# Loads and splits of w_in moved, the routing's by_lo made column by column, table loads moved on TensorE

### What does this kernel compute?

```python
scores = where(mask, scale * q @ k.T, -1e9)        # (4, 8, 576, 64); heads 0-3: window of 32, heads 4-7: window of 128, every 4th
x = softmax(scores) @ v                            # -> (2304, 512)
logits = x @ w_gate + modality_bias[modality_id]   # 8 experts
e_idx = argmax(logits, axis=1)
gate_w = softmax(logits)[arange(N), e_idx]
out[mask_e] = gate_w[mask_e] * (relu(x[mask_e] @ w1[e]) @ w2[e])      # w1[e] 512x1024, w2[e] 1024x512
h = out @ w_in                                     # 512x2048
g = where(h >= 1, h, where(h <= -1, 0, (h + 1) ** 2 / 4))
result = g @ w_out                                 # 2048x512
```

### What was edited?

- The four 1 MB loads of w_in, three of which stood one in each of batches 1 to 3, are issued after the last v.
- GpSimd splits w_in in 16 parts. Eight parts are done around the last batch's stores (four before, four between), and eight in the expert tiles, one after each gather of tiles 2 to 9, in an unrolled piece of the gather loop.
- TensorE reads the table (one wait, five register loads) inside the first expert tile, after the transposes of the next tile's tokens, and no longer ahead of the first transposes.
- by_lo is made by 24 tensor_scalar operations of one column (96x128) each, from a 16-bit row of counts and one number per partition, in place of two tensor_tensor operations of 96x1536.
- VectorE's expert loop runs over the active experts, and no longer over all eight with a test.

```diff
-                load_win(b - 1)
                 next_v(b, 3)
-            load_win(KD - 1)
+            for c in range(KD):
+                load_win(c)
...
+            nc.gpsimd.iota(count16, [[1, P]], base=0, channel_multiplier=0,
+                           allow_small_or_imprecise_dtypes=True).then_inc(cst, 1)
...
-            def win_split(b):
-
-                pool.wait_ge(win_in[b], 16)
-                for i in range(WIN_PARTS):
-                    fs = slice(i * (F2 // WIN_PARTS), (i + 1) * (F2 // WIN_PARTS))
-                    nc.gpsimd.tensor_copy(win_h[:, b, fs], win_raw[:, b, fs]).then_inc(win_hi, 1)
-                    pool.wait_ge(win_hi, b * WIN_PARTS + i + 1)
-                    nc.gpsimd.tensor_tensor(win_l[:, b, fs], win_raw[:, b, fs], win_h[:, b, fs].bitcast(f32), ALU.subtract).then_inc(win_lo, 1)
+            def win_split(n):
+
+                b, i = n // WIN_PARTS, n % WIN_PARTS
+                if i == 0:
+                    pool.wait_ge(win_in[b], 16)
+                fs = slice(i * (F2 // WIN_PARTS), (i + 1) * (F2 // WIN_PARTS))
+                nc.gpsimd.tensor_copy(win_h[:, b, fs], win_raw[:, b, fs]).then_inc(win_hi, 1)
+                pool.wait_ge(win_hi, n + 1)
+                nc.gpsimd.tensor_tensor(win_l[:, b, fs], win_raw[:, b, fs], win_h[:, b, fs].bitcast(f32), ALU.subtract).then_inc(win_lo, 1)
...
-                if b:
-                    win_split(b - 1)
                 if b == B - 1:
-                    win_split(b)
+                    for n in range(WIN_PARTS):
+                        win_split(n)
                 pool.wait_ge(o_ev, HU * b + 4)
...
+                if b == B - 1:
+                    for n in range(WIN_PARTS, WIN_EARLY):
+                        win_split(n)
                 pool.wait_ge(o_ev, HU * (b + 1))
...
+            loop_from = 2 + KD * WIN_PARTS - WIN_EARLY
+            assert loop_from <= NT - 2
+            for number in range(2, loop_from):
+                pool.wait_ge(xtr_done, number + 1)
+                gather_x(sorted_tok[:, number + 1:number + 2])
+                pool.sem_inc(who_in, 1)
+                win_split(WIN_EARLY + number - 2)
             pool.wait_ge(route_done, 1)
             n_tiles = pool.value_load(tbl[0:1, 4 * E:4 * E + 1], min_val=NT - 2, max_val=NT + E - 1)
-            with pool.Fori(2, n_tiles) as i:
+            with pool.Fori(loop_from, n_tiles) as i:
...
-            def tile(t, split):
+            def tile(t, split, between=lambda: None):
...
                 x_transposed(t + 2)
+                between()
                 pe.wait_ge(ht_lo[0], done)
...
-            pe.wait_ge(route_done, 1)
-            n_tiles = pe.value_load(tbl[0:1, 4 * E:4 * E + 1], min_val=NT - 2, max_val=NT + E - 1)
-            n_act = pe.value_load(tbl[0:1, 4 * E + 1:4 * E + 2], min_val=1, max_val=E)
-            tiles0, tiles1, first1 = tiles_of(0), tiles_of(1), first_of(1)
+            table = {}
+
+            def load_table():
+                pe.wait_ge(route_done, 1)
+                table["n_tiles"] = pe.value_load(tbl[0:1, 4 * E:4 * E + 1], min_val=NT - 2, max_val=NT + E - 1)
+                table["n_act"] = pe.value_load(tbl[0:1, 4 * E + 1:4 * E + 2], min_val=1, max_val=E)
+                table["tiles0"], table["tiles1"], table["first1"] = tiles_of(0), tiles_of(1), first_of(1)
+
             x_transposed(1)
-            tile(0, 0)
+            tile(0, 0, load_table)
+            n_tiles, n_act, tiles0, tiles1, first1 = (table[k] for k in ("n_tiles", "n_act", "tiles0", "tiles1", "first1"))
...
-            for c in (slice(0, NR // 2), slice(NR // 2, NR)):
-                nc.vector.tensor_tensor(by_lo[:, c, :], columns[:, c, :], spread(lo_f[:, c], P), ALU.is_equal).then_inc(half_by, 1)
+            for half_ in range(2):
+                for c in range(half_ * (NR // 2), (half_ + 1) * (NR // 2)):
+                    one = nc.vector.tensor_scalar(by_lo[:, c, :], count16, lo_f[:, c:c + 1], None, ALU.is_equal)
+                one.then_inc(half_by, 1)
...
-            with dve.Fori(0, E) as e:
-                tiles = dve.value_load(tbl[0:1, bass.ds(e, 1)], min_val=0, max_val=NT)
-                with dve.If(tiles > 0):
-                    act = dve.value_load(tbl[0:1, bass.ds(e + 3 * E, 1)], min_val=0, max_val=E - 1)
-                    split = dve.snap(act * 4)
-                    first = dve.value_load(tbl[0:1, bass.ds(e + E, 1)], min_val=0, max_val=NT + E - 1)
+            active = dve.value_load(tbl[0:1, 4 * E + 1:4 * E + 2], min_val=1, max_val=E)
+            with dve.Fori(0, active) as a:
+                tiles = dve.value_load(tbl[0:1, bass.ds(a + (6 * E + 3), 1)], min_val=0, max_val=NT)
+                first = dve.value_load(tbl[0:1, bass.ds(a + (7 * E + 3), 1)], min_val=0, max_val=NT + E - 1)
+                split = dve.snap(a * 4)
```

More of the change, by code:

```diff
@@ L60 @@
 WIN_PARTS = 4
+WIN_EARLY = 2 * WIN_PARTS
 XUNITS = 10
@@ L264, in build @@
         far = at(TOKENS, "far", [QP, E], f32)
+        count16 = at(TOKENS, "count16", [QP, P], f16)
         mod_t = at(TOKENS, "mod_t", [NR, QP, 2], i32)
@@ L654, in _ @@
             gather_x(sorted_tok[:, 2:3])
+            loop_from = 2 + KD * WIN_PARTS - WIN_EARLY
[5 more added lines that the diff above has]
+                win_split(WIN_EARLY + number - 2)
             pool.wait_ge(route_done, 1)
             n_tiles = pool.value_load(tbl[0:1, 4 * E:4 * E + 1], min_val=NT - 2, max_val=NT + E - 1)
-            with pool.Fori(2, n_tiles) as i:
-                number = nc.s_assert_within(i, 2, TB - 1, skip_runtime_bounds_check_because="there are at most TB tiles")
+            with pool.Fori(loop_from, n_tiles) as i:
+                number = nc.s_assert_within(i, loop_from, TB - 1, skip_runtime_bounds_check_because="there are at most TB tiles")
                 pool.wait_ge(x_in, number * 16)
@@ L1391, in _ @@
             nc.vector.memset(bank[5], 0.0).then_inc(y_done, 1)
-            dve.wait_ge(cst, 14)
+            dve.wait_ge(cst, 15)
             lg = logits
@@ L1466, in _ @@
             then(nc.vector.reduce_sum(by_active, picked, AX))
-            nc.vector.tensor_copy(tbl[:, 6 * E + 3:8 * E + 3].rearrange("p (k a) -> p k a", k=2), by_active)
+            then(nc.vector.tensor_copy(tbl[:, 6 * E + 3:8 * E + 3].rearrange("p (k a) -> p k a", k=2), by_active))
             then(nc.vector.scalar_tensor_tensor(placed, tf[:, 1, :], float(P), tf[:, 0, :], ALU.mult, ALU.min))
@@ L1514, in _ @@
             w1_low(KD - 1, 0)
-            with dve.Fori(0, E) as e:
-                tiles = dve.value_load(tbl[0:1, bass.ds(e, 1)], min_val=0, max_val=NT)
-                with dve.If(tiles > 0):
-                    act = dve.value_load(tbl[0:1, bass.ds(e + 3 * E, 1)], min_val=0, max_val=E - 1)
-                    split = dve.snap(act * 4)
-                    first = dve.value_load(tbl[0:1, bass.ds(e + E, 1)], min_val=0, max_val=NT + E - 1)
[L1521 to L1526, removed]
+            active = dve.value_load(tbl[0:1, 4 * E + 1:4 * E + 2], min_val=1, max_val=E)
[3 more added lines that the diff above has]
+                split = dve.snap(a * 4)
+                tile(first, split)
+                with dve.If(tiles > 1):
+                    with dve.Fori(1, tiles) as i:
+                        tile(first + i, None)
+                for c in range(KD):
+                    w1_low(c, split + 4)
             def wo_low(c):
```

### Where does the old version spend its time?

One profiled execution on the slowest core, in us unless ns is written; L12 is line 12 of the kernel. 1 busy time (PEld: TensorE's weight loads), 2 busy tenths in 40 slices (PEclk: granted clock), 3 DMA queues, 4 the chain that ended last, 5 costly groups with the idle time before them and its releaser, 6 DMA issues.

```text
span 846.1 us, 15554 instructions
## 1 busy us (share of the span) xinstructions
PE 791.7 (94%) x6042; PEld 682.1 (81%) x6043; DVE 360.1 (43%) x697; ACT 320.4 (38%) x623; POOL 115.6 (14%) x171
## 2 busy tenths in 40 slices
PE   5989993599999999998999999999999999999994
PEld 4868872488888888787988888888888888899993
DVE  3866857622212223425543434333443434353431
ACT  3656541422222224325543433333443334344331
POOL 2063371101101110141000200110011010101001
PEclk9999985699999999999999999999999999999998
DMA  9899934792222214912222422344343233101001
GB/s 175 186 225 237 231 94 119 272 151 37 41 46 50 32 43 110 207 44 63 100 101 104 174 103 100 141 162 138 130 163 127 100 127 114 41 1 38 1 0 38
DMA packets 89918, 92.36 MB, mean 109 GB/s; under 512 B 57776, under 2 KB 63688, under 8 KB 89352
## 3 DMA queue, kind: packets, MB, share of 16 engines
q1 hardware_dynamic: 79048, 71.91, 30.4%
q0 software_dynamic: 5344, 14.69, 8.4%
q10 hardware_dynamic: 5472, 4.99, 1.8%
HBM read 76.61 MB, written 14.96 MB: 108 GB/s over the span
## 4 chain that ended last, share of the span: by engine, by line
PE 89%; DVE 3%; issue 2%; ACT 1%; DMA 1%; DVEq 1%; POOL 0%; SPq 0%; ACTq 0%
PE bank L919 23%; PE bank L921 23%; PE bank L920 23%; PE bank L843 3%; PE bank L821 3%; PE bank L1018 2%; PE bank L1000 2%; PE bank L931 2%; PE bank L805 2%; PE bank L760 1%; PE bank L755 1%; PE bank L905 1%; DMA kn<-in_k 1%; PE bank L1030 1%; PE bank L774 1%
## 5 line engine op out<-in xcount | busy, mean ns | idle before, releaser
L1265 ACT ACTIVATE above<-bank,minus 128x384 f32<-128x384 f32 x96 | 55.8, 582 | 177.8 <-DVE ramp L1550 177.8
L1558 DVE TENSOR_TENSOR ramp<-ramp,above 128x384 f32<-128x384 f32 x96 | 53.6, 558 | 103.5 <-ACT ramp L1266 103.5
L1492 DVE TENSOR_TENSOR hT_l<-bank,hT_h 128x512 fp32r<-128x512 f32 x36 | 24.9, 691 | 141.9 <-ACT hT_h L1181 141.9
L1562 DVE TENSOR_TENSOR g_l<-ramp,g_h 128x384 fp32r<-128x384 f32 x96 | 53.6, 559 | 73.0 <-ACT g_h L1286 73.0
L1550 DVE TENSOR_SCALAR ramp<-bank 128x384 f32<-128x384 f32 x96 | 53.4, 556 | 66.8 <-PE bank L921 66.8
L1286 ACT ACTIVATE g_h<-ramp 128x384 fp32r<-128x384 f32 x96 | 50.4, 525 | 72.4 <-DVE ramp L1558 42.0
L919 PE MATMUL bank<-yT_a,win_h 128*128 128x384 f32 x192 | 65.3, 340 | 2.6 <-DVE yT_a L1543 2.6
L921 PE MATMUL bank<-yT_a,win_l 128*128 128x384 f32 x192 | 65.5, 341 | 0.0
L920 PE MATMUL bank<-yT_a,win_h 128*128 128x384 f32 x192 | 65.2, 340 | 0.0
L921 PE MATMUL bank<-yT_b,win_l 128*128 128x384 f32 x192 | 64.8, 338 | 0.0
L919 PE MATMUL bank<-yT_b,win_h 128*128 128x384 f32 x192 | 64.7, 337 | 0.0
(11 more groups left out here) (236 smaller groups left out, 1623.0 us busy)
## 6 DMA issues: line engine op xcount, KB each, us to landing
sw<-in_moe_w SPq DMA_DIRECT2D x64, 512.0 KB, 5.4
raw<-in_moe_w SPq DMA_DIRECT2D x16, 512.0 KB, 6.3
y_sorted<-y_sb ACTq DMA_DIRECT2D x19, 256.0 KB, 2.5
qn<-in_q SPq DMA_DIRECT2D x32, 144.0 KB, 3.5
kn<-in_k SPq DMA_DIRECT2D x32, 144.0 KB, 3.8
yraw<-y_sorted SPq DMA_DIRECT2D x6, 768.0 KB, 6.6
win_raw<-in_moe_w_in SPq DMA_DIRECT2D x4, 1024.0 KB, 7.5
vn<-in_v SPq DMA_DIRECT2D x32, 80.0 KB, 4.2
```

Source lines behind the costliest of these rows:

```text
L1265: nc.scalar.activation(above[f % 2], u_bank[f % 3][:, 0:TG], ACT.Relu, bias=minus1).then_inc(r_done, 1)
L1492: nc.vector.tensor_tensor(hT_l[:, cs, :].rearrange("p c t -> p (c t)"), bank[3 + half_][:, :], hT_h[:, cs, :].rearrange("p c t -> p (c t)" ...
L1558: nc.vector.tensor_tensor(ramp[f % 2], ramp[f % 2], above[f % 2], ALU.add).then_inc(g_done, 1)
L1562: nc.vector.tensor_tensor(g_l[f % 2], ramp[f % 2], g_h[f % 2].bitcast(f32), ALU.subtract).then_inc(gl_done, 1)
```

### What were the times without the change?

| | |
|---|---|
| time, median of 3 runs | 845.63 us (843.98 to 846.73) |
| profiled execution, its own time | 848.18 us |
| its span | 846.1 us |
| mean granted clock of TensorE | 0.967 |
| TensorE matmul busy | 791.7 us (94%) |
| VectorE busy | 360.1 us (43%) |
| ScalarE busy | 320.4 us (38%) |
| GpSimd busy | 115.6 us (14%) |
| DMA | 92.36 MB, mean 109 GB/s |

### What was predicted before the run?

TensorE was taken to bound the kernel, with gains only where it stands still: 0.6 times 5.0, plus 0.8, plus 1.8, minus 2.5, gives 3.1 us, likeliest 4 us. Forecast 841.6 us, range 837.5 to 846.5 us.

### Did it help?

Run time went down by 0.67%.

The kernel after takes 840.95 us (median of 15 runs, 836.17 to 844.78) against 846.66 us for the kernel before beside it (15 runs, 843.98 to 848.88): ratio 0.9933, 95% interval 0.9915 to 0.9951. That is 5.7 us less by the medians. The profiled executions lie further apart, 846.1 and 834.7 us of span, so their difference of 11.4 us is twice that of the medians, and a single pair of traces must not be read as the effect.

The account below looks back on a forecast made before the run.

Parts of the forecast that it names:

- main step: In attention, loading w_in behind the last batch's v removes a 3.3 us wait and about 1.7 us of slow clock.
- The step that w_in's load holds up attention: In attention, the w_in piece at 47.0 us causes TensorE's wait for k; 5.0 us gained, six chances in ten.
- The step on by_lo: In the routing, 24 operations of 128 16-bit elements take 2.6 us in place of 3.42 us: 0.8 us gained.
- The step on the table loads at the first tile: Before the first transposes, five table loads leave the path; at most 1.8 us gained, as VectorE's third w_l ends at 155.98 us.
- The step that they come back at the second product: Ahead of the first tile's second product, the moved table loads cost up to 3.5 us, say 2.5 us, at full clock.
- any term of the forecast but the first: The first term is attention's, with the wait for k and slow clock gone: 0.6 times 5.0 us.

### Why was the prediction right on the time and wrong on its main step?

The forecast was 841.6 us (837.5 to 846.5), 4.0 us below the 845.63 us of the kernel before; the change gives 840.95 us, 5.7 us below the 846.66 us of the kernel before beside it. Direction and size were right, but the main part of the forecast gain was put in the wrong place. That the number came so near is in part luck: a gain of 2.9 us that had no term and 2 us of cost that did not come stand in for the gain in attention and for by_lo, which cost time instead of saving it.

**Main cause.** The gain comes mostly from the expert stage, from VectorE's loop over the active experts only and TensorE's later table loads together, and not from the move of w_in. With the loads and splits of w_in put back and the rest of the change kept, the kernel took 840.92 us against 846.38 us (ratio 0.994, interval 0.9921 to 0.996), as much as the full change. Moving w_in alone gave 3.2 us, but on top of the rest it added nothing that the times show (840.95 against 840.92 us). In six traces, the stretch from by_lo to the dense block's first operation is 3.7 us shorter on the mean in the three kernels with TensorE's later table loads and VectorE's loop over the active experts. Most of it, 2.9 us, lies at the change of expert and at the start of the dense block, where VectorE's loop acts. The other 1.8 us of the 5.5 us were not traced to a stage; the interval of that run reaches from 3.4 to 6.7 us.

**The step that w_in's load holds up attention.** The prediction took TensorE's 3.3 us wait for k, and the granted clock of 0.57 (a mix of 1.2 and 2.4 GHz) behind it, for the price of a 1 MB piece of w_in, 5 us in all, at six chances in ten. This step failed. With the loads moved and nothing else, one execution still had a 2.7 us wait there and 0.57 behind it; with the loads left in place, two profiled executions had no such wait, while their attention started 3.4 to 3.9 us later (GpSimd's first store of xo_d, half of the values of a batch's tokens, at 45.95 and 46.46 us against 42.58 us). A wait in one trace was read as a feature of the kernel. Something of the effect is left: moving w_in alone gave 843.21 us against 846.38 us (ratio 0.9961, interval 0.9935 to 0.9987), and the third of these stores came at 95.82, 97.69 and 98.72 us in the three traces with the loads moved against 99.05 to 99.53 us in the three without. That it is the transfers and not GpSimd's work is shown as far as it goes: with the splits moved and the loads in place the kernel took 846.9 us (ratio 1.0007, interval 0.9993 to 1.002). The two parts measured alone, 3.2 and 5.5 us, add to 8.6 us, and the full change gives 5.7 us; the intervals are too wide to say whether they overlap.

**The step on by_lo.** The prediction took an operation of 128 16-bit elements at four times the rate, some 108 ns each, and came to 2.6 us for 24. The 24 operations took 3.98 us, one every 162 ns (3.90 us over 24), and with the two large operations put back by_lo took 3.42 us and sorted_tok came 0.57 us sooner. The forecast gain of 0.8 us was a loss of 0.6 us. The Trainium skill ("VectorE: DVE Perf Modes", the TRN2 errata) says that the fixed latency is exposed between instructions, so that many small tiles each pay it; the trace agrees in direction, as from start to start 128 elements in 162 ns are 1.27 ns each, against 1.09 ns in the 1536-element operations (1.67 us apart). How much of the 162 ns is fixed no run separates. The table there in the Trainium skill would give, as an estimate, (58 + 128/4)/0.96 = 94 ns an operation; each lasted 244 ns and one started every 162 ns, and these decide.

**The step on the table loads at the first tile.** The prediction gave at most 1.8 us for taking five register loads out of the path ahead of the first transposes, with VectorE's third w_l as the next limit. This was right: with by_lo as before, the first matmul came 11.36 us after the start of by_lo and not 13.12 us, 1.76 us less, and xT_l followed w_l without idle time.

**The step that they come back at the second product.** The prediction had 2.5 us of the loads' 3.5 us come back there. This term was too large. The second product started after 0.71 us of TensorE idle by issue in the full change (0.68 and 0.45 us in the two other kernels with the later loads). From the start of the transposes ahead of it to that product it was 1.31, 1.28 and 1.06 us, against 0.45, 0.57 and 0.45 us with the loads in their old place: 0.7 us more on the mean. And from the first matmul to the second y_sb, ScalarE's copy of that product, the full change took 16.10 us against 16.07 us; on the mean of three kernels with the later loads and three without, it is 16.38 against 15.83 us. So some 0.5 to 0.7 us of about 3.5 us of loads came back. That the rest ran while TensorE still worked through earlier matmuls is argued from the short gap, not shown by a run.

**What had no term.** VectorE's loop over the active experts only was left out of the sum. At the end of the expert stage VectorE answered ScalarE's first piece of yT 1.23 us sooner, and TensorE waited for it 1.39 us in each of the three kernels with that loop, against 2.62, 2.61 and 2.62 us in the three without it. The granted clock behind the wait stayed at 1.00 where it had been 0.68, 0.68 and 0.57 over 4 us, and from the first matmul behind it to the dense block's first operation on VectorE it took 2.36, 2.36 and 2.38 us against 3.09, 3.92 and 3.70 us. At the change of expert one tile took 12.81 to 12.82 us in place of 13.60 to 13.61 us. On the mean of the three traces of either kind, the stretch that holds both, from the second y_sb to the dense block's first operation, is 2.9 us shorter (216.42 against 219.32 us), more than any term of the forecast but the first. No run took the loop alone, but the others leave little else: the short wait was there with w_in put back (1.39 us) and with the two large by_lo operations put back (1.39 us), and the table loads that were moved are TensorE's, while here TensorE waits for VectorE. VectorE itself stood idle 0.70 to 0.71 us right behind its loop in these three kernels, and 1.94 us in the others.

**What stays open.** Attention's end, from the third xo_d store to oneh, took 30.7 to 35.3 us in six traces, in no order of the changes. It goes with the granted clock from 122 to 126 us: 35.3 and 34.9 us at 0.50 (the kernel before, and the change with the large by_lo operations put back), 32.8 us at 0.71, 32.4 us at 0.84, and 30.7 and 31.1 us at 0.97 and 1.00 (the full change, and the change with w_in put back). This stretch holds 4.6 us of the 11.4 us between the two profiled spans. What sets the time of that fall was not found. Nor was it found why attention begins early and then waits for k in some executions and begins late in others.

### What carries over to other kernels?

A wait in one trace of a stage with full DMA queues may belong to that execution and not to the kernel: compare the same landmark in several traces before a change is credited with it. The place of a register load matters: the same five loads cost 1.8 us where TensorE had no matmul left and the first tile waited for them, and some 0.5 to 0.7 us behind a tile's first product. Loops over inactive cases count as work on every engine that a later stage waits for. Such a wait can cost clock as well: behind TensorE's 1.39 us the granted clock stayed at 1.00 in three kernels, and behind 2.6 us it fell to 0.57 to 0.68 in three others.

### What did the runs show of the hardware?

- A 96x128 16-bit tensor_scalar with one number per partition lasts 244 ns on VectorE and starts every 162 ns; two 96x1536 tensor_tensor operations with the same output take 3.42 us against 3.98 us for 24 of these.
- Executions of the kernel before took 843.04 to 851.12 us in 24 runs, with the mean granted clock between 0.965 and 0.976: 0.965 in the longest and 0.976 in the shortest.
